# Another order of work in the second turn of a recurrent attention and two-MLP kernel

## What was changed

In the first turn, `x_high` and `x_low` of unit 0 go ahead of piece 5. In the second turn, the tasks of SyncE's queue, VectorE, ScalarE and GpSimd stand in another order. In the third and fourth turns some loads and stores of pieces move among their neighbours. No task is added, removed or changed in size.

```diff
 SP_AT = [
...
-    {"load_w": 1, "load_odd": 0, "load_k": 4, "repack": 5, "load_r": 6, "load_v": 8, "keep": {8: 7}, "load": {9: 2, 10: 3}},
-    {"load_w": 2, "load_odd": 16, "load_k": 9, "repack": 12, "load_r": 4, "load_v": 17, "keep": {9: 0, 10: 5, 11: 7, 12: 13, 14: 14, 13: 15},
-     "load": {11: 1, 12: 3, 13: 6, 14: 8, 16: 10, 15: 11}},
-    {"load_w": 5, "load_odd": 8, "load_k": 16, "repack": 19, "load_r": 9, "load_v": 20, "keep": {15: 2, 16: 3, 17: 4, 19: 11, 20: 12, 18: 13, 21:
-     17, 22: 18}, "load": {17: 0, 18: 1, 19: 6, 20: 7, 21: 10, 23: 14, 22: 15}, "load_w2": {16: 21}},
+    {"load_w": 1, "load_odd": 4, "load_k": 0, "repack": 3, "load_r": 7, "load_v": 8, "keep": {8: 5}, "load": {9: 2, 10: 6}},
+    {"load_w": 2, "load_odd": 16, "load_k": 9, "repack": 11, "load_r": 4, "load_v": 17, "keep": {9: 0, 10: 5, 11: 7, 12: 13, 14: 14, 13: 15},
+     "load": {11: 1, 12: 3, 13: 6, 14: 8, 15: 10, 16: 12}},
+    {"load_w": 4, "load_odd": 7, "load_k": 16, "repack": 18, "load_r": 9, "load_v": 20, "keep": {15: 2, 16: 3, 17: 8, 19: 11, 20: 12, 18: 13, 21:
+     17, 22: 19}, "load": {17: 0, 18: 1, 19: 5, 20: 6, 21: 10, 23: 14, 22: 15}, "load_w2": {16: 21}},
...
 DVE_AT = [
...
-     (21, 22), (23, 25)), "output": 31, "state": 33, "x_low": 36, "piece": {0: 24, 1: 28, 2: 29, 3: 30, 4: 32, 5: 35}, "masks": 9, "place_1": 26,
+     (21, 22), (23, 25)), "output": 31, "state": 33, "x_low": 35, "piece": {0: 24, 1: 28, 2: 29, 3: 30, 4: 32, 5: 36}, "masks": 9, "place_1": 26,
...
-    {"bonus": (0, 1), "carry": ((2, 3), (9, 5), (12, 11), (16, 14), (19, 21), (32, 34)), "w_products": 4, "scores": ((6, 7), (20, 8), (22, 27),
-     (23, 28), (25, 29)), "output": 38, "state": 42, "x_low": 40, "max": (15, 17), "gate": (18, 26), "variance": (24, 31), "normalise": (30, 33),
-     "ln_low": (35, 36), "y_low": 41, "piece": {6: 10, 7: 13, 8: 37, 9: 39}},
+    {"bonus": (1, 0), "carry": ((3, 2), (6, 5), (10, 8), (16, 11), (20, 24), (34, 33)), "w_products": 4, "scores": ((13, 14), (15, 17), (21, 22),
+     (26, 25), (27, 30)), "output": 37, "state": 42, "x_low": 40, "max": (12, 18), "gate": (19, 28), "variance": (23, 31), "normalise": (29, 32),
+     "ln_low": (35, 36), "y_low": 41, "piece": {6: 7, 7: 9, 8: 38, 9: 39}},
...
 ACT_AT = [
...
-     3), "k_natural": 24, "output": 26, "x_high": 29, "piece": {0: 4, 1: 6, 2: 13, 3: 23, 4: 25, 5: 28}},
-    {"repack": 31, "side": ((1, 4), (7, 9), (13, 20)), "right": ((2, 3), (8, 6), (11, 10), (15, 12), (18, 19)), "place": (21, 24), "level5": (22,
-     25), "k_natural": 27, "output": 30, "x_high": 35, "exp": (14, 16), "squares": (17, 23), "ln_high": (26, 28), "narrow": (32, 34, 36), "y_high":
-     37, "piece": {6: 0, 7: 5, 8: 29, 9: 33}},
+     3), "k_natural": 24, "output": 26, "x_high": 28, "piece": {0: 4, 1: 6, 2: 13, 3: 23, 4: 25, 5: 29}},
+    {"repack": 32, "side": ((0, 1), (12, 13), (15, 22)), "right": ((3, 4), (7, 6), (9, 8), (14, 10), (18, 19)), "place": (20, 24), "level5": (21,
+     25), "k_natural": 27, "output": 29, "x_high": 34, "exp": (11, 16), "squares": (17, 23), "ln_high": (26, 28), "narrow": (31, 35, 36), "y_high":
+     37, "piece": {6: 2, 7: 5, 8: 30, 9: 33}},
...
 POOL_AT = [
...
-    {"carry": ((1, 0), (3, 2), (4, 6), (5, 7), (8, 12), (10, 13)), "root": (11, 14), "decay": 9, "clear": 15},
+    {"carry": ((0, 1), (4, 2), (5, 3), (6, 7), (8, 9), (13, 12)), "root": (10, 14), "decay": 11, "clear": 15},
```

## The computation

```python
for t in range(S):                       # 768 steps, per batch and head
    cur = einsum('bhd,bhe->bhde', u * k[t], v[t])
    y[t] = einsum('bhd,bhde->bhe', r[t], state + cur)
    state = w[t][..., None] * state + einsum('bhd,bhe->bhde', k[t], v[t])
x = y as (3072 tokens, 384)
h = x @ w_in                             # 384 x 1024
solu = h * softmax(h)
ln = (solu - mean) / sqrt(var + 1e-6) * g_ln
x = ln @ w_out                           # 1024 x 384
r = maximum(x @ w2_in, 0)                # 384 x 2048
out = (r * r) @ w2_out                   # 2048 x 384
```

## Where the time went without the edit

| what | before |
|---|---|
| time, median of 3 | 788.75 us (788.26 to 789.18) |
| the profiled execution's own time | 788.55 us |
| its span | 786.8 us |
| TensorE (PE) busy | 742.2 us, 94% |
| VectorE (DVE) busy | 504.1 us, 64% |
| ScalarE (ACT) busy | 441.1 us, 56% |
| GpSimd (POOL) busy | 164.1 us, 21% |
| chain that ended last, by engine | PE 89%, DVE 3%, ACT 3%, issue 2%, DMA 2% |

### Profiler output for the unedited kernel

The page is one execution under the profiler, slowest core; times in us unless marked ns, Lnnn a source line. Parts: engine busy times, 40 slices in busy tenths (PEclk is TensorE's granted clock), DMA queues, the critical chain, the costliest instruction groups (busy, mean ns, idle before and its releaser), DMA issues.

```text
span 786.8 us, 25069 instructions
## 1 busy us (share of the span) xinstructions
PE 742.2 (94%) x10264; PEld 617.6 (78%) x10264; DVE 504.1 (64%) x1081; ACT 441.1 (56%) x946; POOL 164.1 (21%) x242
## 2 busy tenths in 40 slices
PE   2668989899999999999999999999999999999997
PEld 2558888678888878888888888878887888887886
DVE  6886986878738767637768545858635864623333
ACT  5685875776826756625756624766733573422322
POOL 5342140341312313112313111323101300000000
PEclk9988999999999999999999999999999999999999
DMA  6624828747443744343645343444542433424652
GB/s 185 212 82 119 279 71 310 251 160 252 174 162 108 260 149 146 107 159 109 224 137 176 124 160 107 146 169 157 176 144 72 159 125 126 161 81 154 207 192 90
DMA packets 34017, 125.49 MB, mean 159 GB/s; under 512 B 5104, under 2 KB 10608, under 8 KB 33904
## 3 DMA queue, kind: packets, MB, share of 16 engines
q1 hardware_dynamic: 33264, 123.13, 46.0%
q10 hardware_dynamic: 640, 0.75, 0.3%
HBM read 105.39 MB, written 17.30 MB: 156 GB/s over the span
## 4 chain that ended last, share of the span: by engine, by line
PE 89%; DVE 3%; ACT 3%; issue 2%; DMA 2%; POOL 0%; SPq 0%; ACTq 0%; DVEq 0%; POOLq 0%
PE hid L676 25%; PE acc L693 24%; PE flex L657 13%; PE flex L626 12%; PE flex L554 4%; PE flex L640 3%; PE flex L594 2%; PE flex L581 2%; PE flex L569 1%; PE flex L605 1%; PE flex L558 1%; DMA r_t<-in_rT 1%; PE flex L529 1%; DMA o_stage<-in_w2out 1%; ACT r_right L1090 1%
## 5 line engine op out<-in xcount | busy, mean ns | idle before, releaser
L676 PE MATMUL hid<-y_hi,w 128*128 128x512 f32 (+1 forms) x624 | 201.6, 381 | 1.1 <-ACT y_hi L1090 0.5
L693 PE MATMUL acc<-g_hi,w 128*128 128x512 f32 (+1 forms) x624 | 197.5, 377 | 1.9 <-DVE g_lo L957 1.4
L1326 POOL TENSOR_TENSOR k_t<-k_t,w_up 128x256 f32<-128x256 f32 x120 | 91.4, 780 | 220.5 <-PE flex L554 169.3
L693 PEld LDWEIGHTS acc<-g_hi,w 128*128 128x128 f32 x624 | 114.9, 188 | 24.1 <-issue 2.2
L676 PEld LDWEIGHTS hid<-y_hi,w 128*128 128x128 f32 x624 | 115.0, 188 | 23.8 <-issue 2.1
L953 DVE TENSOR_TENSOR act<-act 128x512 f32<-128x512 f32 (+1 forms) x104 | 74.5, 716 | 83.9 <-ACT g_hi L1090 83.6
L1090 ACT ACTIVATE act<-hid 128x512 f32<-128x512 f32 (+1 forms) x104 | 58.8, 565 | 122.1 <-PE hid L676 114.2
L1090 ACT ACTIVATE r_right<-r_t 64x256 f32<-64x256 f32 x240 | 100.4, 418 | 44.9 <-DVE r_t L867 41.9
L676 PE MATMUL hid<-y_lo,w 128*128 128x512 f32 (+1 forms) x312 | 116.6, 374 | 0.0
L693 PE MATMUL acc<-g_lo,w 128*128 128x512 f32 (+1 forms) x312 | 116.4, 373 | 0.0
L957 DVE TENSOR_TENSOR g_lo<-act,g_hi 128x512 fp32r<-128x512 f32 (+1 forms) x104 | 75.3, 724 | 3.6
(11 more groups left out here) (116 smaller groups left out, 1083.2 us busy)
## 6 DMA issues: line engine op xcount, KB each, us to landing
w<-split_w SPq DMA_DIRECT2D x88, 768.0 KB, 4.5
split_w<-w SPq DMA_DIRECT2D x16, 768.0 KB, 5.8
w_t<-in_wT SPq DMA_DIRECT2D x11, 512.0 KB, 5.7
k_t<-in_kT SPq DMA_DIRECT2D x11, 512.0 KB, 5.9
r_t<-in_rT SPq DMA_DIRECT2D x11, 512.0 KB, 5.2
v_n<-in_vN SPq DMA_DIRECT2D x12, 384.0 KB, 4.8
out<-o_stage SPq DMA_DIRECT2D x5, 768.0 KB, 7.4
o_stage<-in_w2in SPq DMA_DIRECT2D x16, 192.0 KB, 3.5
```

The lines of the kernel that those rows point to most:

```text
L676: last = mm(hid[:, cols], w2[:, step % RING, w, k * P:(k + 1) * P], y[:, k, cols], start=n == 0, stop=n == len(terms) - 1)
L693: last = mm(acc[:, d, cols], w2[:, step % RING, w, rows], gx[:, step % 2, cols], start=j == 0 and n == 0, stop=j == final and n == 2, skip ...
L1326: e.tensor_tensor(halves(k_t[K_BUF[l + 1]][:, half(h)], l)[:, :, 0, :], left, right_w, ALU.mult).then_inc(k_ready[h], 1)
```

## Measured

Change in run time: +0.54%.

The changed kernel takes 792.98 us (median of 6 runs, 791.06 to 793.96); the kernel before, beside it, 788.96 us (6 runs, 786.25 to 789.56). The ratio is 1.0054, with a 95% interval of 1.0036 to 1.0072: slower, by about 4 us. The profiled execution has a span of 791.1 us, against 786.8 us.

The account below looks back on a forecast made before the run. TensorE was taken to set the end, nearly gapless from about 60 us, with gains possible in the head before. The terms 0.5 + 0.8 + 0.5 = 1.8 us gave 786.9 us, range 784.4 to 789.6.

Parts of the forecast that it names:

- three gains at the head of the kernel: Before about 60 us and into the third turn: x split earlier 0.5, VectorE reordered 0.8, k loaded earlier 0.5 us.
- the premise that TensorE is nearly gapless from 60 us on: From about 60 us TensorE hardly waits, so gains or losses before that reach the end almost whole.
- The rival: Second turn: longer VectorE head, odd-step load late behind the repacking; TensorE waits about 2 us more, 790.7 us; slower 0.15.
- x ahead of the weight part: First unit: splitting x first starts the first projection at about 35.0, not 36.39 us; about 0.5 of 1.4 us kept.
- VectorE's new order: Second turn, 50 to 60 us: carries before early scores, one score copy after normalisation; about 0.8 of 1.88 idle us back.
- the first two terms: Splitting the first unit's x earlier, 0.5 us, and reordering VectorE's second turn, 0.8 us.
- The early load of k: Next k goes first in its turn, some 10 us before 69.60 us; 0.5 us of TensorE waits saved in third turn.
- the third term: Asking for the next k some 10 us earlier, in a quiet stretch, saves 0.5 us of third-turn TensorE waits.

## Looking back

### Why the prediction was wrong

The forecast was 786.9 us, 1.8 us faster, from three gains at the head of the kernel; the kernel took 792.98 us, 4 us slower. The step that failed is the premise that TensorE is nearly gapless from 60 us on, so that what counts is the head: the new order of SyncE's queue made two waits after that point, which the sum had at nothing. They are the main cause, and cost about the same. First, the store of part 22 was issued right ahead of the first reload of split weights, which then took 7.22 instead of 4.7 us to land, and TensorE stood still for 2.56 us. With that store put back the kernel took 789.69 us, and 791.05 us with the store moved alone in the kernel before (788.75 us). Second, the next unit's r was issued behind three other tasks, at 74.29 instead of 72.20 us, so that TensorE waited 1.61 us for the bonus product (r times u times k, made by VectorE) and then ran in part at half clock. With r put ahead of them the changed kernel took 789.93 us. With both mended it took 787.21 us, 0.9975 of the kernel before (0.9954 to 0.9995).

- **The sum lacked the store.** The forecast did not speak of the store of part 22; its place moved by one number in the table, and it was passed over as one transfer that changes places with a neighbour. But that neighbour, the repacking (the transfers that move the attention's output into place), waits for the attention's output: a store that could go at about 166 us (the pair issued at 161.14 us took 5.35 us) was issued at 178.50 us. A reload that before arrived 0.3 us before TensorE got to it had no room for 768 KB ahead of it. By the ratios of the runs the store costs 0.44 to 0.45% when undone (1.0054 to 1.0009, and 1.0019 to 0.9975) and 0.21% when added alone to the kernel before; the uncertainty is about 0.3% on the first two and 0.2% on the last, whose interval just reaches no change.

- **The rival named the wrong transfer.** The strongest way to the other side, as told, was a late load of r's odd steps behind the repacking. TensorE waited for them nowhere from 60 to 200 us; the load that came late was the one behind them, that of r. The way in was right (a load pushed back in a busy queue, TensorE waiting about 2 us, 790.7 us), but it was taken as the less likely case (0.15), though the order of the table shows that r waits for the issue of the odd steps, of the store of part 8 and of the load of part 10: 70.59 to 74.29 us, 3.7 us in the trace. With r ahead of them 0.34 to 0.35% came back (1.0054 to 1.0019, and 1.0009 to 0.9975). Not all of that is the bonus product's: in both traces with the early r a wait of 1.75 us near 115 us, for which the profile names no cause, is gone as well, and of the lead of 1.1 us at 77 us at most 0.1 us is left.

- **"x ahead of the weight part" was worth 1.5 us at its start and nothing 5 us later.** The projection did start at 34.92 instead of 36.39 us (about 35.0 was forecast). Then TensorE, which came sooner, waited 1.26 us for the copy of r's first level, which came 0.70 us later (39.56 instead of 38.86 us): VectorE's bonus products started 0.36 us later, as forecast, and by its table it now makes the two halves of r in the other order. The next nine matmuls ran mostly at half clock: 41.79 to 45.54 us, 3.75 us, where the kernel before had 42.02 to 44.19 us, 2.17 us. At that point the changed kernel was 1.4 us behind. The clock was not in the sum.

- **The gain of VectorE's new order was right in direction; its size is open.** The first transposes started 0.84 us earlier in spite of the lag at 45 us, and no longer waited for the normalised tile. The lead was 1.1 us at 77 us, where the first two terms had been put at 1.3 us. But a part of it is the clock, which was at half from 62.5 to 65 us before (0.50) and full after (1.00), and with r put ahead the lead at that place was 0.1 us in one trace and a lag of 0.6 us in the other. No run had VectorE's order alone.

- **The early load of k did what was said of it and had no gain to show by itself.** It was issued 10.5 us earlier and the DMA share from 70 to 78 us fell from 0.90 to 0.70; in the same stretch the late r took back more than the third term's 0.5 us. No run had k alone.

With the two places mended, the kernel comes out at 787.21 us, near the 786.9 us that the three terms had given. That agreement is luck. In that kernel's trace (an execution of 784.99 us, the shortest of ten) TensorE was only 0.1 us ahead at 78 us, where the head is over. The lead of 3.6 us that it had near 142 us came after that, mostly from two waits that the forecast did not speak of: one of 1.20 us near 114 us in the kernel before, which is gone, and one of 2.43 us near 145 us, which is down to 0.24 us. The second was 2.17 us with the store moved alone in the kernel before, and 0.09 to 0.53 us in all four kernels with the rest of the change, so the change shortens it. Which part of it does so, and what TensorE waits for there, the runs do not show.

### What to carry to other kernels

When a diff reorders a queue, go through it transfer by transfer and ask of each what it now stands behind and what stands behind it: a move by one place past a task that waits for a late event is a move by that whole wait, here 12 us. Price the first transfer that the bottleneck engine needs after the moved one, and look in the trace how long before its use it lands; a load that lands just in time has no room for a 768 KB store ahead of it. Try the engine tables and the queue of transfers as separate changes: here two places in the queue lost 5.8 us (792.98 to 787.21 us), more than the rest gave, and no run tells what the engine tables give by themselves. And when a sum comes out right in the end, look in the trace whether the gain stands where the sum had it.

### What the runs showed of the hardware that was not expected

A short idle time of TensorE can be followed by a stretch at half clock and then costs more than itself. After the 1.61 us wait that ended at 81.92 us the granted clock was 0.50 from 83 to 86 us, the level of 1.2 GHz, where it had been 1.00 before, and a group of nine matmuls took 3.65 us (82.99 to 86.64) instead of 2.17 us (82.28 to 84.45). After the 1.26 us wait that ended at 40.49 us it was 0.50 from 42 to 45 us (1.00 before), and nine matmuls took 3.75 instead of 2.17 us. The Trainium skill, in "TensorE: Matmul & The Clock Gate", Part 1, says that the engine's clock is either at 1.2 or at 2.4 GHz by how busy the engine has been; the trace agrees in that the matmuls here follow each other at about 0.43 or 0.23 us, with hardly anything between.

Not every such wait is followed by a fall, and the same wait can be in one execution and not in another. The waits of 2.56 and 2.82 us for the reload were followed by none (the granted clock from 184 to 188 us is 1.00 in the kernel after), the one of 2.86 us with the early r was (0.61 from 184 to 188 us). The 1.75 us near 115 us were followed by half clock in the kernel after (0.50 from 117 to 120 us), and by none at the same place with the store put back. No run here tells which are. Both traces with the late r show a fall after the wait for the bonus product, and none of the other four has one at that place.

A reload issued 1.1 us after a store of the same size on the same queue took 2.5 us longer to land (7.22 against 4.7 us). By the 338 GB/s that the window from 180 to 184 us shows, 768 KB take 2.3 us, an estimate, so the store's own bytes are about enough to explain it. The Trainium skill, in "DMA: Bandwidth & Descriptors", the section on queues, rings and completion order, says that within one queue each DMA engine takes up descriptors in the order of the ring; the trace agrees, in that the store issued at 178.50 us landed at 182.8 us and the reload behind it at 186.8 us, while the DMA share stood at 1.01 from 180 to 184 us. Whether the order in the queue or the shared bandwidth made the 2.5 us was not tried.
